# Product order of the summed pairs, block order of the plain pairs, and the next unit's first gates and value among the second half's output steps

### What does this kernel compute?

```python
# attention over channels: B, N, C = 2, 6016, 256
qn = q / (norm(q, axis=1) + 1e-06);  kn = k / (norm(k, axis=1) + 1e-06)
a = softmax(kn.transpose(0, 2, 1) @ qn / tau);  x = (v @ a).reshape(12032, 256)
# first MLP, d_ff = 1536
x2 = (sigmoid(x @ w_gate) * (x @ w_val)) @ w_out
# second MLP, d_ff = 2048
h = x2 @ w2_in;  out = (h - tanh(h)) @ w2_out
```

### What was edited?

Three parts. (1) The summed P pairs, and the next unit's gate 0, issue M1 M6 M5 M7 M2 in place of M1 M5 M6 M7 M2; tanh and g go in the order A B D C, and VectorE does all four sums before the t sums of the pair before. (2) The two plain P pairs do the blocks that need only the first half of x2 first (A, C of pair 0, then of pair 1), then D, B of both, in rotating banks; the high and low parts of the next unit's v are made at other places. (3) The next unit's gate 0, value 0 and the opening of gate 1 stand between or around the output steps of the second half; the copies of the first half's output banks (`copy_m`) follow gate 0's holds; the first t sum of step 7 goes from GpSimd to VectorE, and the loads, folds of weights and helpers follow.

```diff
+    SEAM_PLACES = {PAIRS - 1: ("g", 0), PAIRS + 3: ("v", 0), BOTH - 1: ("g", 1)}
+    BANK_ORDER = [A_, B_, D_, C_]
+    PLAIN_BLOCKS = [(0, A_), (0, C_), (1, A_), (1, C_), (0, D_), (0, B_), (1, D_), (1, B_)]
-        VT_AT = [0, 1, 2, 3]
+        VT_AT = [None, None, 3, 4]
# GpSimd, both_subs
-                lo_of_x2_t(t, 0, w)
-                ...
                 if nxt:
                     lo_of_vt(t, 0)
+                    lo_of_vt(t, 1)
+                for n in range(4):
+                    lo_of_x2_t(t, n, w)
# ScalarE, both_subs
                 for m in range(PLAIN, PAIRS):
-                    hold_p(t, m, w)
+                    n, before = sub_p(t, m), before_p(t, m)
+                    hold_a(p_steps, p_copied, n, w, *before)
                     hi_of_g(t, m - 1, w, fold)
-                    tanh_of(t, m, A_, w, nxt)
-                    hi_of_t(t, m - 1, w)
+                    hold_d(p_steps, p_copied, n, w, *before, SEAM_M5)
                     if nxt and m in VT_AT:
                         hi_of_vt(t, VT_AT.index(m))
+                    tanh_of(t, m, A_, w, nxt)
+                    tanh_of(t, m, B_, w, nxt)
                     tanh_of(t, m, D_, w, nxt)
-                    tanh_of(t, m, B_, w, nxt)
+                    hi_of_t(t, m - 1, w)
                     tanh_of(t, m, C_, w, nxt)
                 hi_of_g(t, PAIRS - 1, w)
+                hi_of_g(t, PAIRS, w)
                 ...
+                hold_a(gate_steps, gate_copied, n, nxt, *before)
+                hi_of_t(t, PAIRS, w)
+                hold_d(gate_steps, gate_copied, n, nxt, *before, SEAM_M5)
+                for i in range(4):
+                    copy_m(t, 0, w, i)
+                hi_of_g(t, PAIRS + 1, w)
+                ...
+                sigmas(n, 0, nxt, [A_, B_], t)
+                hi_of_g(t, PAIRS + 3, w)
+                hi_of_t(t, PAIRS + 3, w)
+                sigmas(n, 0, nxt, [D_, C_], t)
+                ...
# VectorE, both_subs
-                    add_to_d(p_steps, p_copied, p_summed, n, w, other_summed, other_done, True)
+                    add_to_d(p_steps, p_copied, p_summed, n, w, other_summed, other_done, True,
+                             SEAM_M6)
+                    add_to_c(p_steps, p_summed, n, w, True)
                     second_t_of(t, m - 1, w)
-                    add_to_c(p_steps, p_summed, n, w, True)
-                    for i in TANH_ORDER:
+                    for i in BANK_ORDER:
                         g_of(t, m, i, w)
                 ...
+                sums_and_lo(t, PAIRS, w)
+                add_to_d(gate_steps, gate_copied, gate_summed, n, nxt, p_summed,
+                         4 * SUMMED * (t + 1), True, SEAM_M6)
+                add_to_c(gate_steps, gate_summed, n, nxt, True)
+                for k in range(PAIRS + 1, PAIRS + 5):
+                    sums_and_lo(t, k, w)
+                add_val(n, 0, nxt)
+                sums_and_lo(t, PAIRS + 5, w)
+                sums_and_lo(t, PAIRS + 6, w)
+                products_of(t + 1, 0, nxt)
+                sums_and_lo(t, PAIRS + 7, w)
# TensorE
             def opening_of_p(t, m, w):
                 ...
                 u_product(p_steps, flat, X2, "M1", w)
                 if m == PLAIN:
-                    pe.wait_ge(x2_t_lo, 4 * t + 1)
-                pe.wait_ge(g_made, g_place(t, m - 1, D_))
+                    pe.wait_ge(x2_t_lo, 4 * t + 3)
+                pe.wait_ge(g_made, bank_free(t, m - 1, B_))
+                u_product(p_steps, flat, X2, "M6", w)
+                pe.wait_ge(g_made, bank_free(t, m - 1, D_))
                 u_product(p_steps, flat, X2, "M5", w)
-                ...
-                u_product(p_steps, flat, X2, "M6", w)
             def both_subs(t, w, nxt):
                 ...
+                O(t, PAIRS - 2, w)
                 if nxt:
                     opening_of_seam(t, nxt)
-                    opening_of_o(t, PAIRS - 2, w)
-                    end_of_o(t, PAIRS - 2, w)
+                    O(t, PAIRS - 1, w)
                     end_of_gate(t + 1, 0, nxt)
-                    for k in range(PAIRS - 1, BOTH - 1):
-                        opening_of_o(t, k, w)
-                        end_of_o(t, k, w)
-                    opening_of_o(t, BOTH - 1, w)
+                    for k in range(PAIRS, PAIRS + 3):
+                        O(t, k, w)
+                    opening_of_val(t + 1, 0, nxt)
+                    O(t, PAIRS + 3, w)
+                    end_of_val(t + 1, 0, nxt)
+                    for k in range(PAIRS + 4, BOTH - 1):
+                        O(t, k, w)
                     return
             def body(t, w, w_before, nxt, fold=False):
-                opening_of_val(t, 0, w)
-                end_of_o(t - 1, BOTH - 1, w_before)
-                end_of_val(t, 0, w)
-                for p in range(1, U_PAIRS):
-                    cycle(t, p, w, fold and p == FOLD_AT)
+                opening_of_gate(t, 1, w)
+                O(t - 1, BOTH - 1, w_before)
+                end_of_gate(t, 1, w)
+                opening_of_val(t, 1, w)
+                ...
```

More of the change, by code:

```diff
@@ L85, in attn_two_mlp_kernel @@
         if t:
-            ring_order.append(("v", t, 0))
-            for p in range(1, U_PAIRS):
+            ring_order.append(("v", t, 1))
+            for p in range(2, U_PAIRS):
                 ring_order += [("g", t, p), ("v", t, p)]
[L89 to L95, removed]
+        ring_order += [("P", t, m) for m in range(PLAIN)]
+        for m in range(PLAIN, PAIRS):
+            ring_order += [("P", t, m), ("O", t, m - 2)]
+        for i in range(PAIRS - 2, BOTH):
+            if t < TILES - 1 and i in SEAM_PLACES:
+                ring_order.append((SEAM_PLACES[i][0], t + 1, SEAM_PLACES[i][1]))
+            ring_order.append(("O", t, i))
     ring_place = {key: n for n, key in enumerate(ring_order)}
@@ L634, in rest_of_tile @@
                     load_p(t, m, first)
-                    if m == 0 and not first:
+                    if m == 1 and not first:
                         load_d(t, U_PAIRS - 1)
@@ L638, in rest_of_tile @@
                         load_o(t, m - 2, first)
[L639 to L643, removed]
-                for k in range(PAIRS - 2, BOTH):
+                if t < FOLDS:
+                    if first:
+                        sp.wait_ge(comb_stored[COMBS - 1], 16)
+                    else:
+                        sp.wait_ge(stored, all_stored(sub_no(t - 1, 1)))
+                    load_raw(t)
+                for k in range(PAIRS - 2, BOTH):
+                    if nxt and k == PAIRS - 1:
+                        if b_next != b:
+                            for n in range(FOLDS - 1):
+                                sp.wait_ge(fold_stored[n], 32)
+                        load_gate(t + 1, b_next, 0)
+                    if nxt and k == PAIRS + 3:
+                        load_val(t + 1, b_next, 0)
+                    if nxt and k == BOTH - 1:
+                        load_gate(t + 1, b_next, 1)
+                        for p in range(2):
+                            load_d(t + 1, p)
                     load_o(t, k, first)
             def body(t, b, w, w_before, b_before, nxt, b_next, fold=False):
[L648 to L651, removed]
                 load_val(t, b, 1)
-                if fold:
-                    sp.wait_ge(t_lo_made, BOTH * t)
-                    load_raw(t - 1)
                 load_gate(t, b, 2)
@@ L939, in both_subs @@
                     lo_of_g(t, m - 1, w)
-                    lo_of_t(t, m - 1, w)
                     if nxt and m in VT_AT:
                         lo_of_vt(t, VT_AT.index(m))
-                first_t_of(t, PAIRS - 1, w)
+                    lo_of_t(t, m - 1, w)
                 lo_of_g(t, PAIRS - 1, w)
-                lo_of_t(t, PAIRS - 1, w)
-                for k in range(PAIRS, BOTH):
+                for k in range(PAIRS - 1, BOTH):
                     lo_of_t(t, k, w)
@@ L949, in both_subs @@
                         sum_out(t, 0, w)
+                    if t < FOLDS and k == PAIRS + 4:
+                        lo_of_raw(t)
             def body(t, w, w_before, nxt, fold=False):
                 lo_of_pair(t, 0, w)
-                if fold:
-                    lo_of_raw(t - 1)
                 sum_out(t - 1, 0, w_before)
@@ L1111, in hold_d, with before_p @@
                 act.activation(held[:, HELD_D, 0:w], up[D_][:, 0:w], ACT.Copy).then_inc(copied, 1)
-            def hold_p(t, m, w):
-                n = sub_p(t, m)
+            def before_p(t, m):
                 if m == PLAIN:
[L1116 to L1120, removed]
+                    return val_summed, 4 * pair_no(t, U_PAIRS - 1) if t else None
+                return p_summed, 4 * (sub_p(t, m) - 1)
             def hold_gate(n, w):
@@ L1124, in hold_gate @@
                 hold_d(gate_steps, gate_copied, n, w, val_summed, 4 * (n - 1))
[L1126 to L1129, removed]
             def hold_val(n, w):
```

(120 more changed lines are left out.)

179 lines of the change are left out of this document (85 added, 94 removed).

### What does the profiler show before the change?

The page is one execution under the profiler, slowest core; times in us unless marked ns, Lnnn a source line. Parts: engine busy times, 40 slices in busy tenths (PEclk is TensorE's granted clock), DMA queues, the critical chain, the costliest instruction groups (busy, mean ns, idle before and its releaser), DMA issues.

```text
span 2610.2 us, 32666 instructions
## 1 busy us (share of the span) xinstructions
PE 2269.0 (87%) x11464; PEld 1937.6 (74%) x11464; DVE 1838.7 (70%) x2457; ACT 1369.3 (52%) x2173; POOL 1560.2 (60%) x1095
## 2 busy tenths in 40 slices
PE   9987799889789879879889879988978977987986
PEld 8876677678678678668778767777867867866976
DVE  7687875776676686587586587577667568568567
ACT  6544555555554555555555555555554455455554
POOL 2587565664765655666556565566465565565556
PEclk9998999999999899999999899999999999989998
DMA  9885565466466366366466456446546546536545
GB/s 346 269 285 227 198 196 192 169 214 202 159 241 200 127 227 211 133 223 216 157 240 213 152 191 203 160 171 218 173 155 222 186 141 233 175 127 235 176 166 166
DMA packets 290629, 515.18 MB, mean 197 GB/s; under 512 B 200993, under 2 KB 208417, under 8 KB 290465
## 3 DMA queue, kind: packets, MB, share of 16 engines
q1 hardware_dynamic: 281536, 477.46, 54.3%
q0 software_dynamic: 6352, 33.82, 3.4%
q10 hardware_dynamic: 2576, 1.80, 0.2%
HBM read 461.64 MB, written 51.38 MB: 197 GB/s over the span
## 4 chain that ended last, share of the span: by engine, by line
PE 30%; DVE 15%; POOL 5%; issue 2%; ACT 1%; DVEq 0%; POOLq 0%; ACTq 0%
PE up L1909 18%; PE x_acc L1909 7%; PE acc L1909 5%; DVE v_in L1690 3%; DVE t_even L1690 3%; DVE g L1700 1%; POOL g L878 1%; DVE up L1598 1%; DVE held L1586 1%; DVE up L1591 1%; DVE up L1600 1%; DVE t_even L1679 1%; POOL vt_lo L906 1%; POOL x_lo L887 1%; DVE v_in L1679 1%
## 5 line engine op out<-in xcount | busy, mean ns | idle before, releaser
L1909 PE MATMUL up<-vt_hi,ring 128*128 128x512 f32 (+1 forms) x1848 | 562.0, 385 | 0.0
L846 POOL TENSOR_TENSOR g_lo<-func_out,g_hi 128x512 fp32r<-128x512 f32 (+1 forms) x253 | 313.4, 1269 | 402.6 <-ACT g_hi L1157 402.6
L1586 DVE TENSOR_TENSOR held<-up,held 128x512 f32<-128x512 f32 (+1 forms) x204 | 138.3, 678 | 513.6 <-PE up L1909 513.5
L1909 PE MATMUL up<-x_lo,ring 128*128 128x512 f32 (+1 forms) x648 | 275.1, 425 | 195.2 <-DVE up L1600 144.7
L1909 PE MATMUL up<-x_hi,ring 128*128 128x512 f32 (+1 forms) x1296 | 417.1, 404 | 0.0
L1909 PEld LDWEIGHTS up<-vt_hi,ring 128*128 128x128 f32 x1848 | 347.1, 188 | 63.1
L1909 PE MATMUL x_acc<-g,ring 128*128 128x256 f32 (+1 forms) x2280 | 332.2, 298 | 58.2 <-POOL g L878 58.0
L1909 PEld LDWEIGHTS x_acc<-g,ring 128*128 128x128 f32 x2280 | 316.3, 207 | 75.2 <-POOL g L878 67.5
L1909 PE MATMUL up<-vt_lo,ring 128*128 128x512 f32 (+1 forms) x924 | 357.1, 386 | 0.5 <-DVE up L1600 0.5
L878 POOL TENSOR_TENSOR g<-t_even,g 128x1024 fp32r<-128x1024 f32 (+1 forms) x96 | 232.1, 2418 | 184.9 <-ACT g L1251 184.9
L878 POOL TENSOR_TENSOR g<-v_in,g 128x1024 fp32r<-128x1024 f32 (+1 forms) x96 | 231.3, 2409 | 185.7 <-ACT g L1251 185.7
(11 more groups left out here) (293 smaller groups left out, 4593.8 us busy)
## 6 DMA issues: line engine op xcount, KB each, us to landing
ring<-w_sums SPq DMA_DIRECT2D x264, 896.0 KB, 4.7
ring<-u_records SPq DMA_DIRECT2D x132, 896.0 KB, 6.2
d_ring<-d_records SPq DMA_DIRECT2D x70, 512.0 KB, 6.0
ring<-w_plain SPq DMA_DIRECT2D x24, 512.0 KB, 4.4
qk_in<-in_q SPq DMA_DIRECT2D x29, 384.0 KB, 4.3
u_records<-g POOLq DMA_DIRECT2D x12, 896.0 KB, 11.9
out_rows<-out_sb SPq DMA_DIRECT2D x160, 64.0 KB, 2.0
qk_in<-in_k SPq DMA_DIRECT2D x26, 384.0 KB, 5.4
```

The source lines that it names most:

```text
L846: pool.tensor_tensor(g1_lo[:, i, tail(w)], func_out[:, i, 0:w], g1_hi[:, i, tail(w)].bitcast(F32), ALU.subtract).then_inc(g_lo_made, 2 if ...
L1586: dve.tensor_tensor(u2, up[B_][:, cut], held[:, HELD_A, cut], ALU.add).then_inc(summed, 1)
L1909: mm = pe.matmul(psum, a, b, start=start and n == 0, stop=stop and n == 2, skip_group_check=shared_bank)
```

### How fast was the old version?

| | before |
|---|---|
| median of 2 runs | 2614.07 us (2613.39 to 2614.76) |
| the profiled execution's own time / its span | 2611.99 / 2610.2 us |
| mean granted TensorE clock | 0.957 of full |
| busy: PE (matmul) | 2269.0 us, 87% |
| busy: DVE (VectorE) | 1838.7 us, 70% |
| busy: POOL (GpSimd) | 1560.2 us, 60% |
| busy: ACT (ScalarE) | 1369.3 us, 52% |
| chain that ended last | PE 30%, DVE 15%, POOL 5%, issue 2%, ACT 1% |

### Did it help?

Run time went down by 8.0%.

| | before | after |
|---|---|---|
| median (2 runs each) | 2614.07 us | 2404.60 us (2403.80 to 2405.39) |
| ratio, 95% interval | | 0.9199 (0.9159 to 0.9238) |
| the profiled execution's own time / its span | 2611.99 / 2610.2 us | 2405.39 / 2403.6 us |
| mean granted TensorE clock | 0.957 | 0.984 |
| busy: PE, DVE, POOL, ACT | 87, 70, 60, 52% | 93, 76, 65, 57% |

The kernel is 209.5 us faster, 8%. The forecast was 2465 us, in a range of 2390 to 2555.

The account below looks back on a forecast made before the run. TensorE was taken to bound the kernel, its idle time (about 25 us in each of 12 tile units) being winnable. 95 + 15 + 40 = 150 us, clock gain set against new waits, gave 2465 us, between 2390 and 2555.

Parts of the forecast that it names:

- The summed pairs: TensorE's wait for VectorE's fourth sum, 73 times, 2.0 us mean: M6 first and t sums moved hide 1.3 us each, 95 us.
- The start of the pairs: Two vt parts ahead of the x2 sums empty GpSimd's queue; a third of the 42.8 us g_kept wait goes, 15 us.
- The copies: Second half: the 63.4 us wait on m_copy_a comes from ScalarE copying late; copies coming first save 40 us.
- The second half: The 58.0 us wait on g is full VectorE; gates and value occupy TensorE but add VectorE operations, so nothing taken.
- The clock: TensorE's clock of 0.77 after long waits may give back some 20 us, set against new waits from longer in-order queues.
- The other side: VectorE's added second-half operations cost 65 us, waits move to bank C's g; with 85 us of such losses, 2615 us.
- the sign: The whole kernel gets faster: by over 2% at chance 0.82, within 2% at 0.13, slower at 0.05.

### Why was the prediction right in sign and range, and which terms missed?

The kernel went from 2614.07 to 2404.60 us where 2465 us (2390 to 2555) was forecast. The main cause is the order of VectorE's list: moving its two t sums behind the four sums of a summed pair, alone, took 90 of the 209.5 us (2524.1 us). Second is what came with the spreading of the next unit's first gates and value over the second half: about 62 us, known by difference only, 49 of them in the stretch that was rebuilt. The high and low parts of the next unit's v, made earlier, are third: 32 us alone in the kernel before, and their further placing another 19 us in the changed kernel.

Point by point:

- **The summed pairs, forecast 95 us.** The size was right: 90 us for VectorE's order alone, 104 us with M6 ahead of M5 as well. The reason was half wrong. The forecast gave 0.67 us of 1.3 to the product order and 0.7 to the t sums. The t sums stood in the chain for 1.8 us, more than the whole 1.62 us wait of a pair, because the first of them, 0.4 us of work, ran into a GpSimd instruction and took 1.45 us. So moving them covered the wait, and the product M6, put ahead of M5, had little left to hide: 14 us on top in the kernel before, and nothing in the changed kernel, which with M5 ahead of M6 again took 2405.5 us. That the size came out right is luck: one half was sized too large and the other too small.
- **The start of the pairs, forecast 15 us.** GpSimd's full queue was rightly taken as a cause; the wait that was priced was the wrong one, and the size too small. The forecast took a third off TensorE's 42.8 us wait on g_kept. With the v parts ahead of the x2 sums' parts, alone, the kernel took 2582.2 us, 32 less, while that wait stayed (44.6 us) and the one on VectorE's fourth sum fell from 145.2 to 125.4 us: in one unit, the first summed pair's wait went from 3.78 to 1.43 us. In the changed kernel the wait on g_kept is down to 11.4 us, and putting the v parts' high parts back behind the x2 split brought it to 32.7 us and made the kernel 19 us slower. The stretch at the start of the pairs ran at a clock of 0.77 before, still at 0.77 with the v parts early alone, and at 1.00 in the changed kernel. The new block order of the plain pairs, which looks like the heart of that part, is worth nothing (2404.0 us with the old one), and banks and x2 sums about 2 us.
- **The copies, forecast 40 us.** This step failed. Copying one step earlier, alone, left the time at 2614.7 us: TensorE's wait on the copies fell by 51 us and its wait on GpSimd's g grew by 54. VectorE, busy 14.76 of 15 us, sets the pace of the second half at 4.44 us an output step. The forecast had read that row, and used it for the next term only.
- **The second half, forecast 0.** This step failed as well, the other way. The full VectorE was taken as a reason to expect nothing from work put beside it; the stretch gave 49 us, and the parts not run alone 62 in all. Two things in the traces can carry it, and which does is open. What is moved in is work for TensorE, which idled there: it is busy 83% of one unit's second half where it was busy 69%. And VectorE needs less time for the same work: three groups of its instructions took 258.0 us before and 214.9 in the changed kernel, as its t sums there stood blocked behind GpSimd more rarely. Its idle time ahead of first sums, which fell from 513.6 to 351.5 us, says little of the second half: it is 366.2 us already in the kernel that has all parts but the spreading and the block order.
- **The clock, forecast 20 us and set against new waits.** The same matmuls were busy 43 us less, at a mean clock of 0.984 against 0.957. What of that is the clock was not separated, and a higher mean clock alone bought nothing: with the copies one step earlier it was 0.970 in place of 0.956, at the same time. New waits came too: 34.4 us on g in func_out and 29.8 us on a copy that ScalarE makes of a bank.
- **The other side, VectorE's added operations and a late g of bank C bringing 2615 us.** Neither is there. The 34.4 us of waits on func_out look like it, but in the changed kernel's trace all 30 of them end with the first g of a pair, that of bank A, which now stands behind the moved t sums. The longest, up to 1.9 us, come where a t sum is blocked by GpSimd for 2.5 us.

The terms that missed, 40 us too much for the copies and some 50 to 60 too little for the second half among them, partly cancelled; the sum of 150 us came out 60 short. So the sign rests on a step that held, and the place inside a range of 165 us in part on luck.

The Trainium skill, "SBUF — State Buffer", section "SBUF: two separate sides", says that VectorE and GpSimd take their common port pair as an exclusive lock, for a VectorE instruction with two SBUF inputs against a GpSimd one that reads SBUF, and that the one that starts first holds it for its whole instruction. This case's traces agree: a t sum of the kernel before that began at 909.65 us, inside a GpSimd instruction, ended at 911.10, 0.28 us after that instruction did; t sums of this shape that began while GpSimd ran nothing took 0.42 us.

### What carries over to other kernels?

An in-order engine's chain is priced by reading its timeline between the first and last link: what stands between them, and how long it took there, not how long it takes elsewhere. A wait on one engine is worth its length only if no other engine is full in that stretch; where one is, the wait comes back at the next step. A full engine is not yet a reason to expect nothing from a new arrangement: some 49 us were won in such a stretch, with more work for the idle engine in it and with the full engine's own instructions shorter. Of a change with many parts, run each alone: here one moved line carried 90 us, product order and block order 14 us at most and nothing, and the one part that was not run alone is the one whose cause stays open.

### What did the runs show of the hardware?

A 128x256 subtraction of VectorE with both operands in SBUF took 0.42 us or, in the same loop, 2.5 us. In the kernel before there are 320 of them. The 178 that began while GpSimd ran nothing took 0.42 to 0.43 us, every one; the 142 that began inside a GpSimd instruction took 1.1 to 2.5 us, and every one ended 0.28 to 0.29 us after that instruction. A sum with one operand in PSUM was not held up: at 909.04 us one took 0.70 us, as elsewhere, beside a GpSimd instruction that ran from 908.98 to 910.82. The changed kernel's VectorE and GpSimd in one output step:

```profile
886.75 2.48 DVE L1717 TENSOR_TENSOR v_in<-g_kept,v_in 128x256 f32<-128x256 f32 x1
889.26 0.42 DVE L1720 TENSOR_TENSOR v_in<-v_in,g_kept 128x256 f32<-128x256 f32 x1
```

```profile
886.42 2.52 POOL L888 TENSOR_TENSOR g<-t_even,g 128x1024 fp32r<-128x1024 f32 x1 [1.91 <-ACT g L1252]
```

It began 0.33 us behind GpSimd's and ended 0.29 us after its end (889.23 against 888.94), so about 2 us of VectorE's 4.44 us a step are spent blocked. "VectorE busy 14.76 of 15 us" holds this idling: an instruction that stands blocked counts as busy. The changed kernel has fewer such collisions in its second half (the mean of one group of 40 t sums fell from 2474 to 937 ns), though no edit aimed at them. No run here took the collisions away with all else as it was, so what they cost the whole kernel is open.
